# The three Z stages of a chunked delta-rule scan as block-diagonal products on the full TensorE array

### What does this kernel compute?

```python
k_n = k / (np.linalg.norm(k, axis=-1, keepdims=True) + 1e-06)
for t in range(S):
    y[:, :, t] = einsum('bhd,bhde->bhe', q_t, state)
    v_old = einsum('bhde,bhd->bhe', state, k_t)
    state = state + beta_t * einsum('bhd,bhe->bhde', k_t, v_t - v_old)
# then, on x = y as (3072, 384)
h = x @ w_in[0];  g = (a0 + a1*h + a2*h**2 + a3*h**3) / (1 + |b0|*|h| + |b1|*h**2 + 1e-6);  x = g @ w_out[0]
h = x @ w_in[1];  x = np.maximum(h, 0)**2 @ w_out[1]
```

### What was edited?

The three Z stages become four products each over all 128 rows (one for each pair of heads), with the two heads' blocks on the diagonal of one weight matrix with zeros around them; inv_diag grows from 64 to 128 columns and cross from 64 to 96. So that the second step needs only 96 columns of weights, the two halves of every chunk are stored in turned order. The order of the step changes: end_z of the former group, cross_z of this one and start_z of the next stand in a row, then y_and_state, then M with the products of keys. The own part of y moves from M into y_and_state.

```diff
-        ROWS = H2 + D ... inv_diag 8 * PAIRS * H2, cross 8 * PAIRS * H2
+        ROWS, WIDE = H2 + D, H2 + BL ... inv_diag 8 * PAIRS * P, cross 8 * PAIRS * WIDE
...
             # start_z: waits z_ready >= n - 1, as before
-                    for e in range(2):
-                        own = rows_of(e)
-                        mm = pe.matmul(ps_z[n % 2][own, p, :], inv_diag[own, n % 8, p, :], group(n)[own, p, 0:D2],
+                    mm = pe.matmul(ps_z[n % 2][:, p, :], inv_diag[:, n % 8, p, :], group(n)[:, p, 0:D2],
...
             # cross_z
+                    mm = pe.matmul(ps_c[0:WIDE, p, :], cross[:, n % 8, p, :], z_first[:, p, :], start=True, stop=True)
...
             # end_z
+                    mm = pe.matmul(ps_z[n % 2][0:WIDE, p, :], inv_diag[0:WIDE, n % 8, p, 0:WIDE], z_cross[0:WIDE, p, :],
...
+            def m_and_products(n, new):
                     # M of pair p on its two quarters, then:
+                    for g in new[0:1]:
+                        products(g, p)
+                for g in new[1:]:
+                    products_ready(g)
+                    for p in range(PAIRS):
+                        products(g, p)
...
             # y_and_state now also has, for each pair:
+                    for e in range(2):
+                        own = rows_of(e)
+                        mm = pe.matmul(ps_y[rows_of(1 - e), p, :], z_all[own, n % 2, p, 0:H2],
+                                       group(n)[own, p, D2:D2 + C], start=(p == 0), stop=not has_old, ...)
...
+            start_z(0)
+            stay_warm()
             for n in range(LAST_MM):
+                if 1 <= n <= GROUPS:
+                    end_z(n - 1)
                 if n < GROUPS:
-                    start_z(n)
+                    cross_z(n)
+                if n < GROUPS - 1:
+                    start_z(n + 1)
                 if n >= 2:
                     y_and_state(n - 2)
-                if n < GROUPS:
-                    cross_z(n, mid_group(n))
                 if 1 <= n <= GROUPS:
-                    m_and_q(n - 1)
-                if n < GROUPS:
-                    end_z(n, end_group(n))
+                    m_and_products(n - 1, products_of(n))
```

More of the change, by code:

```diff
@@ L43, in build_attention @@
     D2, H2, SUB = 2 * D, P // 2, P // BL
-    ROWS = H2 + D
+    ROWS, WIDE = H2 + D, H2 + BL
     GP = GROUPS * PAIRS
@@ L84, in end_group, with products_of @@
         return n + LEAD if n < GROUPS - LEAD else None
+    def products_of(n):
+        return tuple(g for g in (mid_group(n), end_group(n)) if g is not None)
     DVE_N = tuple(range(FIRST)) + tuple(mid_group(n) for n in range(TWICE[0], TWICE[1] + 1))
@@ L123, in build_attention @@
         beta, sq_sum, root, norm, key_beta = (common.take(GP) for _ in range(5))
-        cross = late.take(8 * PAIRS * H2).rearrange("p (g q i) -> p g q i", g=8, q=PAIRS)
+        cross = late.take(8 * PAIRS * WIDE).rearrange("p (g q i) -> p g q i", g=8, q=PAIRS)
         iq = late.take(8 * PAIRS * (D + C), ROWS).rearrange("r (g p c) -> r g p c", g=8, p=PAIRS)
@@ L129, in build_attention @@
         norm_work = second_x.take(20 * QP).rearrange("p (i q) -> p i q", i=5)
-        inv_diag = common.take(8 * PAIRS * H2).rearrange("p (g q i) -> p g q i", g=8, q=PAIRS)
+        inv_diag = common.take(8 * PAIRS * P).rearrange("p (g q i) -> p g q i", g=8, q=PAIRS)
         z_first = common.take(PAIRS * D2).rearrange("p (q d) -> p q d", q=PAIRS)
@@ L196, in build_attention @@
         x_rows = x_out.rearrange("(p r) n -> r p n", p=PAIRS)
-        ZERO_CONST, LIMIT_CONST, CROSS_CONST, CONSTS = 1, 4, 10, 13
+        ZERO_CONST, LIMIT_CONST, CROSS_CONST, CONSTS = 1, 4, 12, 15
         def ring(h):
@@ L211, in rows_of, with first_half @@
             return slice(H2 * head, H2 * head + count)
+        def first_half(head):
+            return slice(H2 * head + BL, H2 * head + H2)
         def keys_of(h):
@@ L235, in place @@
         def place(groups, s):
-            at, cols, first, past = slice(BL * s, BL * s + BL), block_cols(s), groups[0], groups[-1] + 1
-            dst = inv_diag[at, first:past, :, cols].rearrange("j g p i -> j (g p) i")
+            at, first, past = slice(BL * s, BL * s + BL), groups[0], groups[-1] + 1
+            dst = inv_diag[at, first:past, :, at].rearrange("j g p i -> j (g p) i")
             return dst, turned()[at, PAIRS * first:PAIRS * past, :]
@@ L300, in store_n @@
                     dst = cross_dram[4 * h:4 * h + 4, :, e].rearrange("g p j i -> j (g p) i")
-                    sp.dma_start(dst, n_all[rows_of(e, BL), half, :, BL:C]).then_inc(n_stored[half], 16)
+                    sp.dma_start(dst, n_all[first_half(e), half, :, 0:BL]).then_inc(n_stored[half], 16)
             def load_blocks(r):
@@ L328, in move_cross @@
                 for e in range(2):
-                    rows = rows_of(e, BL)
-                    sp.dma_start(cross[rows, 4 * h:4 * h + 4, :, BL:C],
-                                 n_all[rows, h, :, BL:C].rearrange("j (g p) i -> j g p i", g=4)
+                    rows = first_half(e)
+                    sp.dma_start(cross[rows, 4 * h:4 * h + 4, :, H2 * e:H2 * e + BL],
+                                 n_all[rows, h, :, 0:BL].rearrange("j (g p) i -> j g p i", g=4)
                                  ).then_inc(cross_moved[h], 16)
@@ L338, in load_cross @@
                 for e in range(2):
-                    sp.dma_start(cross[rows_of(e, BL), four, :, BL:C],
+                    sp.dma_start(cross[first_half(e), four, :, H2 * e:H2 * e + BL],
                                  cross_dram[4 * h:4 * h + 4, :, e].rearrange("g p j i -> j g p i")
@@ L349, in load_inverse @@
                 for s in range(SUB):
-                    sp.dma_start(inv_diag[BL * s:BL * s + BL, four, :, block_cols(s)],
+                    sp.dma_start(inv_diag[BL * s:BL * s + BL, four, :, BL * s:BL * s + BL],
                                  inverse_dram[h // 2, g0:g0 + 4, :, s].rearrange("g p j i -> j g p i")
@@ L458, in _ @@
             pool.memset(limits[:, 1:2], 1e-6).then_inc(const_ready, 1)
-            for e in range(2):
[L460 to L463, removed]
+            for s in range(SUB):
+                at = slice(BL * s, BL * s + BL)
+                pool.wait_ge(const_ready, 4 + s)
+                pool.affine_select(out=before[at, :], in_=before[at, :], compare_op=ALU.is_gt, fill=0.0,
+                                   base=-BL if s % 2 == 0 else 0, pattern=[[1, C]],
+                                   channel_multiplier=-1).then_inc(const_ready, 1)
+            pool.wait_ge(const_ready, 8)
             pool.memset(ident[:, :], 0.0).then_inc(const_ready, 1)
-            pool.wait_ge(const_ready, 7)
+            pool.wait_ge(const_ready, 9)
             pool.affine_select(out=ident[:, :], in_=ident[:, :], compare_op=ALU.not_equal, fill=1.0, base=0,
                                pattern=[[-1, P]], channel_multiplier=1).then_inc(const_ready, 1)
-            pool.wait_ge(const_ready, 8)
+            pool.wait_ge(const_ready, 10)
             eye = iq[:, :, :, 0:D].rearrange("r a p d -> r (a p) d")
@@ L472, in _ @@
                                own[:, 1:2, 0:D].to_broadcast([ROWS, 8 * PAIRS, D]), ALU.add).then_inc(const_ready, 1)
-            pool.wait_ge(const_ready, 9)
+            pool.wait_ge(const_ready, 11)
             pool.memset(cross[:, :, :, :], 0.0).then_inc(const_ready, 1)
@@ L536, in start_z, with cross_z @@
                 for p in range(PAIRS):
-                    for e in range(2):
-                        own = rows_of(e)
-                        mm = pe.matmul(ps_z[n % 2][own, p, :], inv_diag[own, n % 8, p, :], group(n)[own, p, 0:D2],
-                                       start=(p == 0), stop=False, skip_group_check=True)
+                    mm = pe.matmul(ps_z[n % 2][:, p, :], inv_diag[:, n % 8, p, :], group(n)[:, p, 0:D2],
+                                   start=(p == 0), stop=False, skip_group_check=True)
                 mm.then_inc(z_open, 1)
-            def cross_z(n, g):
+            def cross_z(n):
                 pe.wait_ge(z_first_ready, n + 1)
@@ L547, in cross_z, with end_z @@
                     pe.wait_ge(cross_ready, n)
-                if g is not None:
-                    products_ready(g)
                 for p in range(PAIRS):
[L551 to L559, removed]
+                    mm = pe.matmul(ps_c[0:WIDE, p, :], cross[:, n % 8, p, :], z_first[:, p, :], start=True, stop=True)
+                mm.then_inc(cross_done, 1)
+            def end_z(n):
                 pe.wait_ge(cross_ready, n + 1)
-                if g is not None:
-                    products_ready(g)
                 for p in range(PAIRS):
[L565 to L574, removed]
+                    mm = pe.matmul(ps_z[n % 2][0:WIDE, p, :], inv_diag[0:WIDE, n % 8, p, 0:WIDE], z_cross[0:WIDE, p, :],
+                                   start=False, stop=(p == PAIRS - 1), skip_group_check=True)
+                mm.then_inc(z_done, 1)
```

(84 more changed lines are left out.)

### What does the profiler show before the change?

How to read it: one execution, slowest core, us unless ns; L and a number is a source line. 1 busy time by engine, 2 the same in 40 slices (tenths; PEclk the granted TensorE clock), 3 DMA queues, 4 the chain that set the end, 5 groups by cost and what they waited for, 6 DMA issues and landing times.

```text
span 1102.7 us, 25705 instructions
## 1 busy us (share of the span) xinstructions
PE 1029.9 (93%) x10186; PEld 869.4 (79%) x10186; DVE 664.5 (60%) x1124; ACT 594.0 (54%) x1160; POOL 465.3 (42%) x737
## 2 busy tenths in 40 slices
PE   9677677788889999999999999999999999999998
PEld 7376676688878888888888888888888888888887
DVE  5985586234459988797878879854343433333332
ACT  3653444334569787777877788653333323333322
POOL 4284804783059887778777878300000000000000
PEclk9898889899999999999999999999999999999999
DMA  9978787567522010100101011140101001010000
GB/s 215 203 159 172 161 184 157 116 139 196 127 66 72 15 58 1 58 1 1 59 1 58 1 58 59 42 129 1 58 1 32 26 1 58 1 58 1 3 28 29
DMA packets 177816, 77.27 MB, mean 70 GB/s; under 512 B 139456, under 2 KB 165184, under 8 KB 176576
## 3 DMA queue, kind: packets, MB, share of 16 engines
q1 hardware_dynamic: 167712, 70.90, 25.9%
q10 hardware_dynamic: 9984, 4.72, 1.7%
HBM read 54.63 MB, written 20.71 MB: 68 GB/s over the span
## 4 chain that ended last, share of the span: by engine, by line
PE 82%; issue 4%; POOL 4%; DVE 3%; DMA 3%; SPq 2%; ACT 1%; ACTq 0%; POOLq 0%; DVEq 0%
PE ps L1178 11%; PE ps L1180 11%; PE ps L1179 11%; PE ps L1164 11%; PE ps L1166 11%; PE ps L1165 11%; PE ps L588 3%; PE ps L553 2%; PE ps L539 2%; PE ps L567 2%; POOL shared L452 2%; POOL scan_x L445 1%; PE ps L608 1%; PE ps L493 1%; PE ps L618 1%
## 5 line engine op out<-in xcount | busy, mean ns | idle before, releaser
L1164 PE MATMUL ps<-x_split,weights 128*128 128x512 f32 x576 | 224.9, 390 | 2.7 <-DVE g_lo L1325 2.2
L1178 PE MATMUL ps<-g_hi,weights 128*128 128x512 f32 x576 | 224.2, 389 | 0.1
L1165 PE MATMUL ps<-x_split,weights 128*128 128x512 f32 x576 | 224.1, 389 | 0.0
L1166 PE MATMUL ps<-x_split,weights 128*128 128x512 f32 x576 | 224.1, 389 | 0.0
L1180 PE MATMUL ps<-g_hi,weights 128*128 128x512 f32 x576 | 224.1, 389 | 0.0
L1179 PE MATMUL ps<-g_lo,weights 128*128 128x512 f32 x576 | 224.1, 389 | 0.0
L1335 DVE TENSOR_TENSOR common<-common 128x512 f32<-128x512 f32 x96 | 66.3, 691 | 135.4 <-ACT common L1237 133.8
L1243 ACT ACTIVATE g_hi<-common 128x512 fp32r<-128x512 f32 x96 | 60.7, 633 | 142.1 <-PE ps L1180 137.6
L1164 PEld LDWEIGHTS ps<-x_split,weights 128*128 128x128 f32 x576 | 108.1, 188 | 26.4 <-DVE g_lo L1325 3.3
L1406 POOL TENSOR_TENSOR common<-common,g_hi 128x512 f32<-128x512 f32 x96 | 124.5, 1297 | 9.0 <-DVE g_hi L1313 9.0
L1399 POOL TENSOR_TENSOR common<-common 128x512 f32<-128x512 f32 x96 | 124.3, 1295 | 8.2 <-POOL common L1392 0.2
(11 more groups left out here) (117 smaller groups left out, 1917.3 us busy)
## 6 DMA issues: line engine op xcount, KB each, us to landing
scan_late<-kq_in SPq DMA_DIRECT2D x10, 896.0 KB, 7.3
shared<-w_in SPq DMA_DIRECT2D x32, 192.0 KB, 2.6
shared<-w_out SPq DMA_DIRECT2D x32, 192.0 KB, 3.2
scan_late<-q_in SPq DMA_DIRECT2D x12, 448.0 KB, 4.8
x_first<-y_t ACTq DMA_DIRECT2D x48, 96.0 KB, 3.5
shared<-x_first SPq DMA_DIRECT2D x6, 768.0 KB, 5.9
x_second<-shared SPq DMA_DIRECT2D x6, 768.0 KB, 4.2
shared<-x_second SPq DMA_DIRECT2D x6, 768.0 KB, 5.9
```

Of the source, the lines that this page charges most:

```text
L1164: pe.matmul(bank(n), lo, x_hi[:, slot, k, :], start=(k == 0), stop=False)
L1165: pe.matmul(bank(n), hi, x_lo[:, slot, k, :], start=False, stop=False)
L1166: mm = pe.matmul(bank(n), hi, x_hi[:, slot, k, :], start=False, stop=(k == KT - 1))
L1178: pe.matmul(ps_y[m], lo, g_hi[:, d, :], start=(f == 0), stop=False)
```

### What were the times without the change?

| | us |
|---|---|
| median of 3 runs | 1102.09 (1099.27 to 1104.61) |
| profiled execution, its own time | 1104.39 |
| its span in the profile | 1102.7 |
| PE busy (matmuls) | 1029.9 |
| PEld busy (weight loads) | 869.4 |
| DVE / ACT / POOL busy | 664.5 / 594.0 / 465.3 |

### What happened to the run time?

New time over old: 1.0518, so slower.

| | before | after |
|---|---|---|
| median, us | 1100.74 (1099.27 to 1104.61, 4 runs) | 1158.24 (1156.07 to 1160.89, 4 runs) |
| profiled span, us | 1102.7 | 1158.5 |
| last record of start_z begins, us into the span | 307.5 | 358.8 |
| last copy of y begins, us into the span | 318.2 | 374.5 |
| TensorE's matmul records | 10186 | 9034 |

The ratio is 1.0518, 95% interval 1.0477 to 1.0559: the change makes the kernel 57.5 us slower. Nearly all of it lies in the scan: its last copy of y starts 56.3 us later, and from there to the end of the span it takes 784.0 us against 784.5. Most of it comes in the first half of the loop: from start_z of group 0 to start_z of group 24 the kernel before took 146.4 us (50.3 to 196.7) and the changed one 188.6 (50.3 to 238.9), and from there to start_z of group 47 it was 110.2 against 119.0.

A forecast was written before the change was run, and what follows sets the result against it. TensorE was taken to set the pace in the loop's second half. Weight loads +11, products alone +5, switching and start_z's wait +3, issue gaps -3 and ScalarE waits -3 gave +13, so 1115 us, 8 in 10 between 1098 and 1132.

The forecast's parts named there:

- start_z waiting for scale_z with only cross_z between, with the switching about 0.1 us a step: +3: TensorE's step: switching between full array and quarters, plus start_z's wait for scale_z, cost about 0.1 us a step, +3 us.
- Full weight loads take about 0.11 us each, +0.35 us a step, +11: start_z and cross_z: eight full loads need some 0.85 us against 0.66 to 0.68 a stage; +11 us over some 32 steps.
- In the second half of the loop TensorE itself sets the pace: Loop's second half: TensorE's time for a step counts, one end_z starting 3.94 us behind the other.
- Gaps put down to issue should shrink by a sixth: -3: TensorE: 24 of 144 matmul records a step go, so gaps put down to issue shrink by a sixth, -3 us.
- Waits for ScalarE's copies go: -3: Between the Z stages: waits for ScalarE's copies go, -3 us.
- Second group of products alone in steps 2 to 8: +5: Products of keys: M hides only one group, so the second stands alone, seven times about 0.7 us, +5 us.

### Why was the prediction wrong?

The prediction said slower, 1115 us between 1098 and 1132; the kernel took 1158.24, from 1100.74. The direction held, and the size missed by a factor of four (57.5 us against 14). The direction is in part luck: the loss came from a term that the prediction put at next to nothing, while its largest term, the longer weight loads, hardly showed where it was tried alone.

The main cause is the place of start_z in the step. It stands right behind cross_z and writes the PSUM bank that VectorE's scale_z of the group two earlier has to read first. In the kernel before, no wait of TensorE for scale_z shows; in the changed one start_z waited 52.7 us for it, 34 times, up to 4.9 us. Moving start_z behind y_and_state, with the full array kept, brought the kernel to 1115.79 us, 42.5 us less. The new order with the former quarter products took 1141.01 us, 40 us more than the kernel before, and the full array products in the former order 1107.71 us, 6.7 us more. The order carries most of the loss. The two together cost 10.8 us more than the sum of the two alone, for which no run shows the reason.

- **"start_z waiting for scale_z with only cross_z between, with the switching about 0.1 us a step: +3".** This is the step that failed. The dependency was seen, and its price left out VectorE's queue. Ahead of scale_z stand effective_q, which can start only when the M just in front of end_z is done, and behind that all of VectorE's side work of the step (pieces of the inversion, norms, splitting of weights): 4.2 us in the step at 183 us. With this side work moved ahead of effective_q the kernel took 1136.46 us, and the waits for scale_z fell from 26.9 us to 6.4 between 150 and 250 us and from 52.7 to 37.7 in the whole loop. In a step without side work only 0.06 us of wait was left; in the steps with it the two engines took turns, 10.8 us a step instead of 4.5. The switching was too small as well: one change from quarters to the full array costs 0.17 us (start_z took 1.06 us right behind quarter products and 0.89 behind a full stage).
- **The clock.** The prediction had no term for it. In the stretch of the long waits the granted clock fell to 0.73 and 0.76 (0.85 and 0.98 between 150 and 250 us before), and since TensorE's work was then one half of the taking of turns, its slower pace went straight into the step: 7.3 us for work that takes 4.5 at full clock. With the waits filled by idle matmuls, whose results nobody reads, the steps in the same stretch took 9.41 us, 4.94 of them fill, less than the 10.48 without. How much of the 57.5 us the clock carries in all was not isolated. The Trainium skill, "TensorE: Matmul & The Clock Gate", section "What's actually happening", has it that the throttled state is the default and activity releases it. The runs agree: the kernel with the full array in the former order kept TensorE busy and stood at 1.00 up to group 24, and fell to 0.53 for 6 us behind a wait of 3.4.
- **"Full weight loads take about 0.11 us each, +0.35 us a step, +11".** The 0.11 us is right for 128 columns, and what was added up from it isn't. With full products in the former order a step took 4.57 us, against the 3.94 that the prediction took from the kernel before: +0.63. Of this the loads of start_z, 128 columns wide, are 0.21 (0.89 us for the stage, where quarters take 0.68). The stages with 96 columns are as short as before, 0.68 us for cross_z right behind a full stage, where the prediction priced cross_z like start_z; behind quarter products they took 0.85, which is the switch, twice a step in that kernel. The Trainium skill, "TensorE: Matmul & The Clock Gate", section "LDWEIGHTS (loading the stationary operand)", puts a load in ns at its columns over 1.2, by estimate 107 for 128 columns. The traces agree, with eight in 0.89 us. The Trainium skill, "TensorEngine Tiling (Array Packing)", section "Key Properties", says that a change of tiling mode drains the engine. The trace agrees in that a change costs time, the 0.17 us between 0.89 and 1.06.
- **"In the second half of the loop TensorE itself sets the pace", at 3.94 us a step.** That was a short step. The 23 steps behind group 24 took 4.79 us on average before, and 4.83 with full products in the former order, whose good step is 4.57: the longer stages went for the most part into time in which TensorE had stood still (it was busy for 95.4 us of the 110.9 behind group 24 before, and for all of them with full products). In the medians the form alone cost 6.7 us, and in the two profiled executions the scan ended at the same time.
- **"Gaps put down to issue should shrink by a sixth: -3".** Far too small. These gaps, in which the profile shows nothing that TensorE waits for, were 34.2 us of the loop before. With the Z stages as full products there were none in five kernels and one of 1.7 us in the sixth. Together with shorter waits and the higher clock they are what can pay for the longer stages; their shares were not separated. In proportion to the 24 of up to 144 records saved it can't be read.
- **"Waits for ScalarE's copies go: -3".** Right in kind: 2.4 us became 0.6.
- **"Second group of products alone in steps 2 to 8: +5".** No run isolates it.

The rest, 15 us with start_z moved, isn't settled. In the profiled executions start_z of group 24 came 156.5 us behind that of group 0, against 146.4 before; from there to start_z of group 47 it was 107.0 against 110.2, no longer than before. With the side work moved as well the kernel took 1114.42 us, no less: 3.0 us were left of the wait for scale_z, but 15.3 us of wait for effective_q and 7.5 more for the inverses had come. That the full array itself keeps a part of these 15 us is not ruled out. A third PSUM buffer for Z, which would loosen the dependency without any move, wasn't tried: all eight banks are in use.

### What carries over to other kernels?

When a change moves a write to a buffer closer to the read that must come before it, the price of the wait is the reading engine's whole queue, from the last instruction that it had to wait for up to that read, and not the length of the read alone: list that queue for the worst step. Side work that was free can stop being free when two engines release one another once in a step. Take the pace of a loop from many steps and not from a good one. And time the parts of a change apart where they can be, as order and form here: the full-array form that looked costly by its weight loads cost 6.7 us, and the order that looked free cost 40.

### What did the runs show of the hardware?

- Gaps on TensorE with nothing that it is seen to wait for, 34.2 us in the loop of before, up to 3.6 us long, came with up to 144 matmul records of quarters a step; with the same records in the new order there were 10.6 us. With 24 of up to 120 records full there were none in four kernels and 1.7 us in a fifth, and none either where the idle fill brought the records of a step to about 160. So the mere number of records isn't what makes them. What does was not tested.
- In y_and_state of the changed kernel 16 records of quarter products, each with its load, come every 0.23 us, 14 ns apart on average, where the eight loads of start_z, 128 columns wide, are 0.11 us apart. The timeline, 299 to 300 us, the first records of two pairs of heads:

```profile
299.60 0.14 PEld L605 LDWEIGHTS ps<-scan_late,scan_x 64*64 64x64 f32 x2
...
299.83 0.14 PEld L605 LDWEIGHTS ps<-scan_late,scan_x 64*64 64x64 f32 x2
```

- A full product that is released by a wait begins its weight load only then: at 188.00 us of the changed kernel the first load and the first matmul of start_z start together. Where idle matmuls on the full array ran up to it, its first load started 0.10 us ahead of its first matmul (185.09 and 185.19 us). start_z took 1.10 us at full clock in the first case and 0.87 in the second.
